# Linear attention and two networks on one core: range checks, weight splits and scans put elsewhere in the order of each engine

## The edit

- The keys and queries of the second tile are loaded by a transfer behind that of its alphas, as those of the first tile already were, with a semaphore of their own for each.
- The two range checks of a tile are separate functions. For tiles three and four they stand before step 0 and between gate and rounding of steps 0 to 2; for later tiles one stands between gate and rounding of the step in which the tile is scored and the other in the next, where before both stood behind the rounding of the step ahead.
- The weight splits of the first network stand right behind the rounding (ScalarE) and the activation (VectorE) of their step, and two of them one step later, one of them one step earlier.
- The forward scan of the fifth tile stands before step 0's activation and the backward one behind it; before, both stood behind it.
- Four engines wait, before their branch to the recurrent program, until SyncE has issued the last store.

```diff
@@ -54,14 +54,14 @@
 FIRST_SCORE_AT = (3, 6, 9, 12)
 DECAYS_LEAD = 3
 SCALE_LEAD = 2
-CHECK_LEAD = 1
 
 WARM_UP = (14, 8, 3, 2)
 
 
 W_ORDER = [(kind, g) for g in range(NGRP) for kind in ("in", "out")]
 
-W1_AT = {2: 0, 3: 2, 4: 4, 5: 6, 6: 8, 7: 10}
+
+W1_AT = {2: 1, 3: 3, 4: 4, 5: 6, 6: 7, 7: 10}
 W2_AT = {FG * (n // 2 + 1) + 2 * (n % 2) + 2: n for n in range(len(W_ORDER))}
 X2_AT = 4
 
@@ -94,17 +94,18 @@
     with ExitStack() as outer:
         out_of_range = outer.enter_context(nc.sbuf_tensor("out_of_range", [1, 1], mybir.dt.int32))
         out_stored = outer.enter_context(nc.semaphore("out_stored"))
+        stores_issued = outer.enter_context(nc.semaphore("stores_issued"))
         range_judged = outer.enter_context(nc.semaphore("range_judged"))
         semaphores = outer.enter_context(ExitStack())
         flags = {}
         block = outer.enter_context(nc.Block())
         chunked_program(nc, block, semaphores, att_in, v_first, v_in, w_in1, w_out1, w_in2, w_out2, out, out_of_range,
-                        out_stored, range_judged, flags)
-        recurrent_program(nc, block, semaphores, raw, out, out_stored, flags)
+                        out_stored, stores_issued, range_judged, flags)
+        recurrent_program(nc, block, semaphores, raw, out, out_stored, stores_issued, flags)
 
 
 def chunked_program(nc, block, semaphores, att_in, v_first, v_in, w_in1, w_out1, w_in2, w_out2, out, out_of_range,
-                    out_stored, range_judged, flags):
+                    out_stored, stores_issued, range_judged, flags):
 
     with ExitStack() as ctx:
         def sb(name, shape, dt=F32):
@@ -220,7 +221,7 @@
         init_vec = sem("init_vec")
         act_warm = sem("act_warm")
         a_loaded = [sem(f"a_loaded{i}") for i in range(BATCH + 2)]
-        kq_loaded = sem("kq_loaded")
+        kq_loaded = [sem(f"kq_loaded{i}") for i in range(2)]
         v_loaded = [sem(f"v_loaded{i}") for i in range(BATCH + 2)]
         w_loaded = [sem(f"w_loaded{i}") for i in range(len(W_ORDER))]
         w_hi_split = sem("w_hi_split")
@@ -284,10 +285,10 @@
                 if t >= BATCH + 2:
                     sp.wait_ge(range_checked, 2 * (t - 1))
                     sp.wait_ge(y_made, t - 1)
-                first = 0 if t else KQ_W
+                first = KQ_W if t < len(kq_loaded) else 0
                 sp.dma_start(slot(t)[:, first:ATT_W], att_in[t, :, first:ATT_W]).then_inc(a_loaded[slot_of(t)], 16)
-                if t == 0:
-                    sp.dma_start(slot(t)[:, 0:first], att_in[t, :, 0:first]).then_inc(kq_loaded, 16)
+                if t < len(kq_loaded):
+                    sp.dma_start(slot(t)[:, 0:first], att_in[t, :, 0:first]).then_inc(kq_loaded[t], 16)
 
             def load_values(t):
                 if t < BATCH:
@@ -354,6 +355,7 @@
                 for m in range(KT):
                     sp.wait_ge(o_free[m], NBLK + n + 2)
                     sp.dma_start(out[m * P:(m + 1) * P, n * BLK:(n + 1) * BLK], out_stage[:, m, :]).then_inc(out_stored, 16)
+            sp.sem_inc(stores_issued, 1)
 
         @block.gpsimd
         def _(pool):
@@ -367,6 +369,8 @@
             pool.wait_ge(init_pool, 4)
 
             def scale_keys(t):
+                if t < len(kq_loaded):
+                    pool.wait_ge(kq_loaded[t], 16)
                 pool.wait_ge(from_end_made, t + 1)
                 nc.gpsimd.tensor_tensor(keys(t), keys(t), from_end(t)[:, :, 0:TILE], ALU.mult).then_inc(k_scaled, 1)
 
@@ -400,11 +404,13 @@
 
         @block.scalar
         def _(act):
-            def check_ranges(t):
+            def check_from_end(t):
                 act.wait_ge(from_end_made, t + 1)
                 past(act, range_checked, 2 * t)
                 nc.scalar.activation(pairs(squares[:, :]), from_end(t), ACT.Square,
                                      accum_out=ranges[:, 0, t:t + 1]).then_inc(range_checked, 1)
+
+            def check_to_token(t):
                 act.wait_ge(to_token_made, t + 1)
                 act.wait_ge(range_checked, 2 * t + 1)
                 nc.scalar.activation(pairs(squares[:, :]), decays(t), ACT.Square,
@@ -480,12 +486,14 @@
             nc.scalar.activation(squares[:, 0:1], ones[:, :], ACT.Copy).then_inc(act_warm, 1)
             act.wait_ge(act_warm, 1)
             copy_keys(0)
-            check_ranges(0)
+            check_from_end(0)
+            check_to_token(0)
             x_high(0)
             first_state(0)
             split_w(0)
             copy_keys(1)
-            check_ranges(1)
+            check_from_end(1)
+            check_to_token(1)
             x_high(1)
             first_state(1)
             copy_keys(2)
@@ -496,27 +504,34 @@
                 last_x_high(m)
             first_state(2)
             first_state(3)
+            check_from_end(2)
             for g in range(2 * STEPS + LAG):
                 n, f = divmod(g, FT)
                 if g < 2 * STEPS:
                     gate(g)
+                    if g == 0:
+                        check_to_token(2)
+                    if g == 1:
+                        check_from_end(3)
+                    if g == 2:
+                        check_to_token(3)
+                    for t in tiles_at(g, 0):
+                        check_from_end(t)
+                    for t in tiles_at(g, 1):
+                        check_to_token(t)
                     high(g)
+                for m, at in W1_AT.items():
+                    if g == at:
+                        split_w(m)
                 if g >= FT and f == LAG - 1:
                     evacuate(n - 1)
-                if g in (0, 1):
-                    check_ranges(2 + g)
                 if g == FLAG_AT:
                     load_flag("act", act)
-                for t in tiles_at(g, -CHECK_LEAD):
-                    check_ranges(t)
                 for t in tiles_at(g, 0):
                     if t < TILES - BATCH:
                         copy_keys(t)
                 for t in tiles_at(g, 1):
                     x_high(t)
-                for m, at in W1_AT.items():
-                    if g == at:
-                        split_w(m)
                 if g - (STEPS - FT) in W2_AT:
                     split_w(len(W_ORDER) + W2_AT[g - (STEPS - FT)])
                 if f == X2_AT and NBLK - 1 <= n < 2 * NBLK - 1:
@@ -526,7 +541,7 @@
         def _(dve):
             seed_cols = pairs(seeds[:, :])[:, :, 0:1]
 
-            def make_decays(t):
+            def make_from_end(t):
                 past(dve, to_token_made, t)
                 nc.vector.memset(seed_cols, 1.0).then_inc(seeded, 1)
                 wait_loaded(dve, a_loaded, t)
@@ -534,19 +549,28 @@
                 loaded = slot(t)[0:ROWS, KQ_W:ATT_W]
                 nc.vector.tensor_tensor_scan(slot(t)[0:ROWS, ATT_W:SLOT_W], loaded, seeds[:, :], 0.0, ALU.mult,
                                              ALU.max).then_inc(from_end_made, 1)
+
+            def make_to_token(t):
+                loaded = slot(t)[0:ROWS, KQ_W:ATT_W]
                 dve.wait_ge(from_end_made, t + 1)
                 nc.vector.reciprocal(seed_cols[:, ::-1, :], from_end(t)[:, :, TILE - 1:TILE]).then_inc(seeded, 1)
                 dve.wait_ge(seeded, 2 * t + 2)
                 nc.vector.tensor_tensor_scan(loaded[:, ::-1], loaded[:, ::-1], seeds[:, :], 0.0, ALU.mult,
                                              ALU.max).then_inc(to_token_made, 1)
 
+            def make_decays(t):
+                make_from_end(t)
+                make_to_token(t)
+
             def scale_keys(t):
-                if t == 0:
-                    dve.wait_ge(kq_loaded, 16)
+                if t < len(kq_loaded):
+                    dve.wait_ge(kq_loaded[t], 16)
                 past(dve, k_scaled, t)
                 nc.vector.tensor_tensor(keys(t), keys(t), from_end(t)[:, :, 0:TILE], ALU.mult).then_inc(k_scaled, 1)
 
             def scale_queries(t):
+                if t < len(kq_loaded):
+                    dve.wait_ge(kq_loaded[t], 16)
                 dve.wait_ge(to_token_made, t + 1)
                 nc.vector.tensor_tensor(queries(t), queries(t), to_token(t)[:, :, 0:TILE], ALU.mult).then_inc(q_scaled, 1)
 
@@ -661,10 +685,16 @@
                 x_low(t)
             for m in range(KT):
                 last_x_low(m)
+            make_from_end(BATCH)
             for g in range(2 * STEPS + LAG):
                 n, f = divmod(g, FT)
                 if g < 2 * STEPS:
                     activate(g)
+                if g == 0:
+                    make_to_token(BATCH)
+                for m, at in W1_AT.items():
+                    if g == at + 1:
+                        split_w(m)
                 if g >= FT and f == LAG - 1:
                     evacuate(n - 1)
                 for t in tiles_at(g, 0):
@@ -674,11 +704,8 @@
                     x_low(t)
                     if t < TILES - BATCH:
                         update_state(t)
-                for t in tiles_at(g, -DECAYS_LEAD):
```

(10 more changed lines are left out.)

## The program it belongs to

```python
def _attn_ref(q, k, v, alpha):            # each (4, 8, 768, 48), float32
    state = np.zeros((B, H, D, D), dtype=np.float32)
    for t in range(S):
        state = alpha[:, :, t, :, None] * state + np.einsum('bhd,bhe->bhde', k[:, :, t], v[:, :, t])
        y[:, :, t] = np.einsum('bhd,bhde->bhe', q[:, :, t], state)

def _moe_ref(x, w_in, w_out):             # (3072, 384), (384, 2048), (2048, 384)
    h = x @ w_in
    relu6 = np.clip(h + 3.0, 0.0, 6.0)
    return ((h * relu6 / 6.0) @ w_out)

def _moe2_ref(x, w_in, w_out):
    r = np.maximum(x @ w_in, 0.0)
    return ((r * r) @ w_out)

def reference(**kwargs):
    attn_out = _attn_ref(**attn_kwargs)
    x = np.ascontiguousarray(attn_out.transpose(0, 2, 1, 3)).reshape(B * S, H * D)
    x = _moe_ref(x=x, **moe_kwargs)
    return _moe2_ref(x=x, **moe2_kwargs)
```

## Baseline

| | |
|---|---|
| median of 3 runs | 897.42 us (897.28 to 897.43) |
| the profiled execution | 898.06 us, span 896.3 us |
| PE (TensorE matmul) | 887.6 us busy, 99% |
| PEld (TensorE weight load) | 734.4 us, 82% |
| DVE (VectorE) | 318.8 us, 36% |
| ACT (ScalarE) | 337.1 us, 38% |
| POOL (GpSimd) | 310.1 us, 35% |

### One profiled run, no edit

The page is one execution under the profiler, slowest core; times in us unless marked ns, Lnnn a source line. Parts: engine busy times, 40 slices in busy tenths (PEclk is TensorE's granted clock), DMA queues, the critical chain, the costliest instruction groups (busy, mean ns, idle before and its releaser), DMA issues.

```text
span 896.3 us, 12705 instructions
## 1 busy us (share of the span) xinstructions
PE 887.6 (99%) x5032; PEld 734.4 (82%) x5032; DVE 318.8 (36%) x502; ACT 337.1 (38%) x602; POOL 310.1 (35%) x244
## 2 busy tenths in 40 slices
PE   8999999999999999999999999999999999999998
PEld 7878888888888888888888888888888888888886
DVE  8686445335425443452234431221121211211211
ACT  4645343343333432433344543332423332433332
POOL 1654243343424333433232333232323232333232
PEclk9999999999999999999999999999999999999999
DMA  9522111111210211110023200000000000000000
GB/s 355 227 63 84 49 50 49 51 48 50 97 51 3 95 49 49 49 50 10 14 92 106 71 1 0 36 1 1 36 1 1 36 1 0 36 1 1 36 0 37
DMA packets 19820, 44.53 MB, mean 50 GB/s; under 512 B 3248, under 2 KB 9648, under 8 KB 19760
## 3 DMA queue, kind: packets, MB, share of 16 engines
q1 hardware_dynamic: 19760, 43.71, 13.9%
HBM read 37.01 MB, written 4.72 MB: 47 GB/s over the span
## 4 chain that ended last, share of the span: by engine, by line
PE 96%; DVE 2%; ACT 1%; DMA 1%; issue 1%; SPq 0%; DVEq 0%; ACTq 0%
PE h_ps L798 44%; PE o_ps L811 43%; PE att_ps L711 2%; PE att_ps L748 2%; PE att_ps L751 2%; PE att_ps L721 1%; DMA x_mid<-att_in 1%; PE att_ps L768 1%; DVE w_in_lo L618 0%; DVE x_mid L535 0%; DVE masked_t L568 0%; DVE x_mid L540 0%; PE o_ps L732 0%; ACT h_gate L447 0%; PE h_ps L732 0%
## 5 line engine op out<-in xcount | busy, mean ns | idle before, releaser
L379 POOL TENSOR_TENSOR g_parts<-h_act,g_parts 128x512 fp32r<-128x512 f32 x192 | 251.3, 1309 | 561.6 <-ACT g_parts L455 561.6
L811 PE MATMUL o_ps<-g_parts,w_out_hi 128*128 128x512 f32 x1152 | 327.2, 390 | 0.0
L798 PE MATMUL h_ps<-x_parts,w_in_hi 128*128 128x512 f32 x1152 | 297.7, 394 | 0.0
L811 PEld LDWEIGHTS o_ps<-g_parts,w_out_hi 128*128 128x128 f32 x1152 | 216.3, 188 | 44.8
L798 PEld LDWEIGHTS h_ps<-x_parts,w_in_hi 128*128 128x128 f32 x1152 | 213.0, 188 | 44.9 <-issue 0.7
L455 ACT ACTIVATE g_parts<-h_act 128x512 fp32r<-128x512 f32 x192 | 121.3, 632 | 292.0 <-PE o_ps L811 240.3
L603 DVE SCALAR_TENSOR_TENSOR h_act<-h_ps,h_gate 128x512 f32<-128x512 f32 x96 | 66.4, 691 | 290.5 <-ACT h_gate L450 290.5
L811 PE MATMUL o_ps<-g_parts,w_out_lo 128*128 128x512 f32 x576 | 165.7, 389 | 0.0
L798 PE MATMUL h_ps<-x_parts,w_in_lo 128*128 128x512 f32 x576 | 161.8, 390 | 0.0
L600 DVE SCALAR_TENSOR_TENSOR h_act<-h_gate,h_ps 128x512 f32<-128x512 f32 x96 | 65.6, 683 | 184.3 <-ACT h_gate L447 184.3
L798 PEld LDWEIGHTS h_ps<-x_parts,w_in_lo 128*128 128x128 f32 x576 | 108.1, 188 | 22.8
(11 more groups left out here) (104 smaller groups left out, 386.5 us busy)
## 6 DMA issues: line engine op xcount, KB each, us to landing
inputs<-att_in SPq DMA_DIRECT2D x20, 770.0 KB, 4.4
w_in_raw<-w_in SPq DMA_DIRECT2D x8, 768.0 KB, 8.5
w_out_raw<-w_out SPq DMA_DIRECT2D x8, 768.0 KB, 8.8
result<-inputs SPq DMA_DIRECT2D x18, 256.0 KB, 2.4
inputs<-v_in SPq DMA_DIRECT2D x20, 192.0 KB, 4.6
x_mid<-att_in SPq DMA_DIRECT2D x3, 770.0 KB, 8.9
x_parts<-tails SPq DMA_DIRECT2D x120, 16.0 KB, 2.1
first_v<-v_first SPq DMA_DIRECT2D x4, 384.0 KB, 10.6
```

The source lines that it names most:

```text
L379: nc.gpsimd.tensor_tensor(g_parts[:, g % 2, 1, :], h_act[:, g % 2, :], g_parts[:, g % 2, 0, :].bitcast(F32), ALU.subtract).then_inc(g_lo, 1)
L798: last = nc.tensor.matmul(h_ps[g % 2][:, :], w[:, m, cols], x_parts[:, n % 2, part, m, :], start=m == 0 and i == 0, stop=m == KT - 1 and i ...
L811: return nc.tensor.matmul(o_ps[m][:, :], w[:, f, m * P:(m + 1) * P], g_parts[:, g % 2, part, :], start=f == 0 and w is w_out_hi and part = ...
```

## A guess before measuring

TensorE was taken to bound the kernel where the change acts. Gains of 0.15 us at the start and 0.3 + 1.05 us from two waits, 0 at the end, sum to 1.5 us: 897.4 becomes 895.9 us, range 895.1 to 896.9.

## Timing with the edit

New time over old: 0.9981, so close to no change.

The changed kernel takes 895.65 us (895.51 to 896.10, 18 runs) against 897.38 us (897.26 to 897.97, 18 runs) before: a ratio of 0.9981, 95% interval 0.9974 to 0.9988, or 1.73 us less. Its profiled execution took 895.64 us, with a span of 893.9 us.

What follows compares the result with a forecast made beforehand.

Steps and rivals of the forecast that it cites:

- within 0.2%: Whole kernel: time within 0.2% of the kernel before, chance 0.56, against 0.38 for faster and 0.06 for slower.
- The two waits of TensorE in steps 2 to 4: First network steps: TensorE's waits for an activation and the fifth tile's mask both go, about 0.3 + 1.05 us.
- one explanation forecast for both: First network steps: range checks, two scans and the 3.94 us weight split stand in front of activations, causing both waits.
- all three were counted on together: First network steps: single checks, scans around the first activation and splits behind activations together remove 0.3 + 1.05 us.
- The start: Before the networks: VectorE runs up to 1.1 us earlier, but ScalarE's rounding takes most back; 0.15 us gained.
- The end: After the last store is issued: store landing and SyncE's branch cover the four branches; 0, at worst some tenths.
- strongest case for a slower kernel: Kernel end: branches and code loading outlast the last store by 3 us or more, about 899.3 us; slower chance 0.06.
- Later steps: Later network steps: checks and splits move within slack of engines under 40% busy; nothing gained.

## Looking back

### Why the prediction was right, and where it was not

The time fell from 897.38 to 895.65 us, a ratio of 0.9981 (0.9974 to 0.9988); 895.9 us had been forecast, with "within 0.2%" the likeliest case. It is 0.19%, so which side of 0.2% it fell on was close to chance. The main cause is the order of the first network steps: it shortens the stretch from the first network matmul to ScalarE's last copy from 865.53 to 864.18 us, and with that order alone in the kernel before the stretch was 864.17 us and the time 1.38 us lower.

**The two waits of TensorE in steps 2 to 4: right, 1.35 us forecast, 1.36 us measured.** The forecast counted the 0.40 us wait for an activation as 0.3 us against back-to-back matmuls and the 1.02 us wait for the fifth tile's mask as 1.05 us. Both are gone, and nothing came in their place. With only the fifth tile's scans moved, the first wait stayed, at 0.48 us, and cost 0.37 us, so the sizes of the two terms are right as well.

**What holds the two waits: one explanation forecast for both, and in fact two.** The forecast saw the range checks, the two scans and the 3.94 us weight split of VectorE in front of the activations. The first wait came from ScalarE, by a term that the forecast left out: ScalarE's rounding of a weight group, from 32.56 to 34.03 us, stood with the checks in front of the gate of step 1, and the activation waited for that gate. With only the scans moved, this wait stayed. With the weight splits moved alone (which takes the rounding out of that step) or the range checks alone, it went. The second wait, for the mask, came from VectorE's split, and there the cost was less its place in the queue than its length: with only the scans moved it began as long after the first network matmul as before (8.4 and 8.3 us), took 1.76 us instead of 3.94, and the mask was in time. It takes 1.75 us beside a GpSimd that is idle when it starts. In the kernel before two GpSimd instructions ran one behind the other in front of its work:

```profile
35.04 1.19 POOL L375 TENSOR_TENSOR inputs<-inputs 112x512 f32<-112x512 f32 x1
...
36.19 1.29 POOL L379 TENSOR_TENSOR g_parts<-h_act,g_parts 128x512 fp32r<-128x512 f32 x1
```

The split began at 35.15 us and ended at 39.09, 1.6 us after the second of them (37.48 us), about its own length. The prediction took the 3.94 us as the cost of the split and did not see this. The Trainium skill, in "SBUF — State Buffer", section "Who interferes with whom", says that VectorE and GpSimd share one pair of ports under an exclusive lock, and that a VectorE instruction with two SBUF inputs contends with a GpSimd instruction that reads SBUF. The traces agree, also for the forward scan of the fifth tile: 1.23 us alone, it ended 1.1 us after GpSimd's weight subtraction whether that was over at 27.92, 28.02 or 28.90 us.

**Which move it takes: all three were counted on together, and one does it all.** With the weight splits moved alone the stretch was 864.17 us, the whole gain; with the scans around the first activation alone 864.54 us (only the mask's wait gone); with the range checks alone 864.77 us (both waits gone, and a new one of 0.3 us for GpSimd's low part, which VectorE's earlier split held up).

**The start: right, and too small to show in the times.** The forecast was 0.15 us, since the second tile's alphas bring VectorE forward by up to 1.1 us but ScalarE's rounding of the first weight group, which waits for its own transfer, holds the key copy behind it. With the separate transfer alone the time fell by 0.21 us, and with the transfer put back into one piece in the changed kernel it rose by 0.11 us, neither beyond the measurement's uncertainty. The traces say more. In ten of them the first network matmul came 10.29 to 10.49 us after that rounding began: 10.29 us in the three with the separate transfer, 10.40 us in the mean of the seven without. By these few traces the piece is worth about 0.1 us. The 0.63 us by which the first two traces differ is mostly luck of the landing, which came 0.50 us earlier in the changed kernel's; two executions of the changed kernel themselves began their first network matmul at 26.23 and 25.71 us.

**The end: the step that failed.** The forecast said that the landing of the stores covers the four branches, "0, at worst some tenths". It gained about 0.4 us. In six traces with the waits before the branches the stretch from ScalarE's last copy to the end was 3.49 to 3.66 us, in eight without them 3.91 to 4.12 us; with the waits taken out of the changed kernel it was 4.09 us again and the time 895.96 us, and with the waits alone in the kernel before it was 3.62 us. That the waits do it is shown. How is inferred: without them a code-load packet goes out 1.4 us after the last copy's start, among the stores' data, and the stores land a median of 2.8 or 2.9 us after issue; with them it goes out at 2.8 us, when the data are through, and they land after 2.3 us. The forecast looked at whether the branches end before the stores do, and not at what their code load does to the stores. Its strongest case for a slower kernel looked at the same code loading and had the sign wrong; its 899.3 us does not follow from its "3 us or more" either, since 895.9 and 3 us make 898.9 us and 899.3 takes 3.4.

Together: 1.36 + 0.4 + about 0.1 us is 1.9 us, a little above the 1.73 us measured; the start's spread from run to run is larger than that remainder. The forecast of 1.5 us lacked the term of the end and was otherwise as close as these runs can tell.

**Later steps: right, nothing.** Behind step 4 checks and splits moved within slack; TensorE is busy without a break from 40 to 120 us.

### What to carry to other kernels

Before a long instruction of VectorE that delays a queue is moved, look at what GpSimd runs beside it: if VectorE reads two tiles in SBUF while GpSimd reads there too, its duration in the trace can hold a wait, as the 3.94 us here did, and shifting either engine can be worth as much as the reordering. Trace each wait back by itself to the queue that caused it: the two here, ten microseconds apart, came from two engines. Cut every trace at fixed events (first matmul of the main loop, last copy, end): here the middle repeats to 0.03 us while the start scatters by half a microsecond, so parts tell what whole times cannot. At the end of a kernel, let the branches wait until the last stores are issued; here that was worth 0.4 us.

### What the runs showed of the hardware that was not expected

One code-load packet of 0.01 MB among the last stores goes with 0.43 us more at the end of the span (means of eight and six traces). VectorE's split, which takes 1.75 us by itself, stood from 35.15 us on while not one but two GpSimd instructions ran, until 37.48 us, and took 3.94 us. The load of the first weight group, issued before 5 us, landed at times that differ by up to 1.75 us from one execution to the next (its rounding, waiting for the transfer, began at 14.69 to 16.44 us), and with it moved the first network matmul, between 25.7 and 26.9 us.
